# Another order of the early loads, and other slots for the first weight splits, in a fused attention and two-layer kernel

## The diff under test

The tuple `EARLY_WEIGHTS` names the slots in which weight steps 0 to 3 are split, on ScalarE and on GpSimd: 3, 6, 9, 12 become 3, 8, 14, 17 (slots 16 to 18 score no pair). In SyncE's list, weight step 0 goes behind the q and k of tile 1, and steps 1 to 4, which stood together ahead of the loads of tiles 2 to 4, are spread among them. The loads, their sizes and what each waits for stay the same.

```diff
--- before.py
+++ after.py
@@ -168,7 +168,7 @@
 PAIRS = CHUNK_UNITS // 2
 DIVIDE_LAG, T_LAG_EARLY, W_LAG_EARLY = 1, 2, 3
 EARLY_SLOTS = PAIRS + W_LAG_EARLY
-EARLY_WEIGHTS = (3, 6, 9, 12)
+EARLY_WEIGHTS = (3, 8, 14, 17)
 READY_TILES = CH // P - 1
 
 
@@ -492,16 +492,23 @@
             load_first_half(sp, q_raw, q_t, 1)
             load_v(0)
             load_v_sinks(0)
-            load_weights(0)
             load_qk(2)
             load_qk(3)
+            load_weights(0)
             load_v(1)
-            for step in range(1, RING):
-                load_weights(step)
-            for t in range(2, 5):
-                load_qk(2 * t)
-                load_qk(2 * t + 1)
-                load_v(t)
+            load_qk(4)
+            load_weights(1)
+            load_qk(5)
+            load_weights(2)
+            load_v(2)
+            load_qk(6)
+            load_qk(7)
+            load_weights(3)
+            load_v(3)
+            load_weights(4)
+            load_qk(8)
+            load_qk(9)
+            load_v(4)
             load_k_sinks(1)
             load_v_sinks(1)
             for step in range(RING, LOADED):
```

## What the kernel has to compute

```python
def _attn_ref(q, k, v, n_sink, window):      # q, k, v: (2, 8, 768, 64); n_sink 4, window 128
    scores = (1.0 / np.sqrt(D)) * np.matmul(q, k.transpose(0, 1, 3, 2))
    pos = np.arange(S)
    rel = pos[:, None] - pos[None, :]
    keep = (pos[None, :] < int(n_sink)) | ((rel >= 0) & (rel < int(window)))
    scores = np.where(keep, scores, -1000000000.0)
    a = np.exp(scores - np.max(scores, axis=-1, keepdims=True))
    a = a / (np.sum(a, axis=-1, keepdims=True) + 1e-09)
    return np.matmul(a, v)

def _moe_ref(x, w_in, w_out):                # 512 -> 2048 -> 512
    h = x @ w_in
    return (h * (1.0 / (1.0 + np.exp(-1.702 * h)))) @ w_out

def _moe2_ref(x, w_gate, w_val, w_out):      # 512 -> 1536 -> 512
    gate = 1.0 / (1.0 + np.exp(-(x @ w_gate)))
    return (gate * (x @ w_val)) @ w_out

def reference(**kwargs):
    ...
    x = attn_out.transpose(0, 2, 1, 3).reshape(B * S, H * D)      # 1536 tokens x 512
    return _moe2_ref(x=_moe_ref(x=x, **moe_kwargs), **moe2_kwargs)
```

## Where the time went without the edit

| | |
|---|---|
| time, median of 3 runs | 679.13 us (678.24 to 679.37) |
| the profiled execution, its own time | 680.7 us |
| its span in the profile | 678.9 us |
| mean granted TensorE clock | 0.995 |
| PE busy | 663.9 us (98%) |
| POOL busy | 395.4 us (58%) |
| DVE busy | 374.6 us (55%) |
| ACT busy | 366.9 us (54%) |

### One profiled run, no edit

The page is one execution under the profiler, slowest core; times in us unless marked ns, Lnnn a source line. Parts: engine busy times, 40 slices in busy tenths (PEclk is TensorE's granted clock), DMA queues, the critical chain, the costliest instruction groups (busy, mean ns, idle before and its releaser), DMA issues.

```text
span 678.9 us, 10823 instructions
## 1 busy us (share of the span) xinstructions
PE 663.9 (98%) x3562; PEld 550.0 (81%) x3562; DVE 374.6 (55%) x979; ACT 366.9 (54%) x750; POOL 395.4 (58%) x483
## 2 busy tenths in 40 slices
PE   7798999999999999999999999999999999999998
PEld 6687888888788888888888888888888888888886
DVE  7688455766445447555565542233686676545322
ACT  5698556665555456556666454344355445453431
POOL 6487456667654567665557337566708566548550
PEclk9989999999999999999999999999999999999999
DMA  6624342333232432335241212221001110223301
GB/s 181 203 79 148 143 140 94 118 116 99 105 125 94 136 98 89 114 109 187 94 141 63 93 63 94 93 94 63 31 32 63 63 62 32 94 94 124 113 12 63
DMA packets 24664, 67.13 MB, mean 99 GB/s; under 512 B 3712, under 2 KB 3712, under 8 KB 24608
## 3 DMA queue, kind: packets, MB, share of 16 engines
q1 hardware_dynamic: 24288, 65.91, 28.9%
q10 hardware_dynamic: 320, 0.52, 0.3%
HBM read 63.28 MB, written 3.15 MB: 98 GB/s over the span
## 4 chain that ended last, share of the span: by engine, by line
PE 89%; DVE 1%; ACT 0%; issue 0%; ACTq 0%
PE ps L1264 22%; PE ps L1266 22%; PE ps L1265 22%; PE ps L1347 5%; PE ps L1349 5%; PE ps L1348 5%; PE ps L1249 1%; PE ps L1251 1%; PE ps L1250 1%; PE ps L1214 1%; PE ps L1213 1%; PE ps L1223 1%; PE ps L1224 1%; PE ps L1258 1%; PE ps L1222 0%
## 5 line engine op out<-in xcount | busy, mean ns | idle before, releaser
L593 POOL TENSOR_TENSOR w_lo<-w_raw,w_hi 128x256 fp32r<-128x256 f32 x312 | 244.0, 813 | 162.2 <-ACT w_hi L659 138.3
L1264 PE MATMUL ps<-x_hi,w_hi 128*128 128x512 f32 (+2 forms) x340 | 136.8, 402 | 0.4 <-DVE x_lo L1074 0.4
L1266 PE MATMUL ps<-x_hi,w_lo 128*128 128x512 f32 (+2 forms) x340 | 131.9, 388 | 0.0
L1265 PE MATMUL ps<-x_lo,w_hi 128*128 128x512 f32 (+2 forms) x340 | 131.7, 387 | 0.0
L1066 DVE TENSOR_TENSOR g_lo<-g_raw,g_hi 128x512 fp32r<-128x512 f32 x76 | 64.9, 858 | 75.0 <-ACT g_hi L703 74.5
L659 ACT ACTIVATE w_hi<-w_raw 128x1024 fp32r<-128x1024 f32 x66 | 69.8, 1057 | 50.5 <-PE ps L1266 43.4
L608 POOL TENSOR_TENSOR w_lo<-w_raw,w_hi 128x256 fp32r<-128x256 f32 x77 | 61.8, 839 | 47.5 <-ACT w_hi L671 47.4
L995 DVE SCALAR_TENSOR_TENSOR g_raw<-g_raw,ps 128x512 f32<-128x512 f32 x60 | 41.2, 687 | 67.0 <-ACT g_raw L749 56.5
L1264 PE MATMUL ps<-g_hi,w_hi 128*128 128x512 f32 x192 | 78.0, 406 | 0.0
L1266 PE MATMUL ps<-g_hi,w_lo 128*128 128x512 f32 x192 | 75.2, 392 | 0.0
L1265 PE MATMUL ps<-g_lo,w_hi 128*128 128x512 f32 x192 | 75.1, 391 | 0.0
(11 more groups left out here) (143 smaller groups left out, 1364.0 us busy)
## 6 DMA issues: line engine op xcount, KB each, us to landing
w_raw<-in_w SPq DMA_DIRECT2D x78, 512.0 KB, 3.3
q_raw<-in_q_t SPq DMA_DIRECT2D x48, 128.0 KB, 3.5
w_raw<-in_w_joint SPq DMA_DIRECT2D x12, 512.0 KB, 3.2
k_raw<-in_k_t SPq DMA_DIRECT2D x44, 128.0 KB, 3.4
v_raw<-in_v_t SPq DMA_DIRECT2D x12, 256.0 KB, 3.6
out_x<-spare_hi SPq DMA_DIRECT2D x8, 256.0 KB, 2.2
out_x<-g_raw SPq DMA_DIRECT2D x4, 256.0 KB, 6.0
k_raw<-in_k_t ACTq DMA_DIRECT2D x4, 128.0 KB, 3.4
```

The costliest lines, as they stand in the source:

```text
L593: pool.tensor_tensor(w_lo[:, slot, at:at + part], w_raw[:, slot, at:at + part], w_hi[:, slot, at:at + part].bitcast(F32), ALU.subtract).th ...
L1264: pe.matmul(ps[:, bank, to], hi, act_hi, start=first, stop=False, skip_group_check=True)
L1265: pe.matmul(ps[:, bank, to], hi, act_lo, start=False, stop=False, skip_group_check=True)
L1266: return pe.matmul(ps[:, bank, to], lo, act_hi, start=False, stop=last, skip_group_check=True)
```

## Expected

The prediction took ScalarE to set the pace in the first 70 us, TensorE to bound after 75 us. Its terms, 6.4 + 0.8 + 0.7 + 1.0 - 1.0 = 7.9 us, took 679.1 to 671.2 us, range 669.0 to 674.5 us.

## Measured

New time over old: 0.9921, so faster.

| | before | changed |
|---|---|---|
| time, median of 4 runs | 679.25 us (678.24 to 679.91) | 673.78 us (673.71 to 673.82) |
| the profiled execution, its own time | 680.7 us | 673.71 us |
| its span | 678.9 us | 671.9 us |
| mean granted TensorE clock | 0.995 | 1.0 |

The ratio is 0.9921 (95% interval 0.9903 to 0.9938): the kernel is faster by 5.5 us. The span of the profiled execution shrinks by more, 7.0 us, because that execution of the kernel before was one of its longer ones: it lies 1.45 us above the median. The times of the kernel before spread over 1.7 us here, those of the changed kernel over 0.1 us.

A forecast was written before the change was run, and what follows sets the result against it.

The forecast's parts named there:

- The main cause: Early slots: ScalarE's 6.37 us wait for k of tile 2, queued behind weight steps 1 to 4, goes; 6.4 us saved.
- The clock: The 5 us after that wait: TensorE, granted 0.58 of its clock, has stretched slots; 0.8 us saved.
- Tile 1: First q, k of tile 1 pass ahead of weight step 0; of 1.25 us waited, 0.7 us saved.
- The splits: Two of four 1.05 us weight copies on ScalarE move later, one into idle slots; 1.0 us leaves the chain.
- ScalarE sets the pace, TensorE follows: First 70 us: ScalarE does softmax and the splits of q, k, v and weights in program order; TensorE follows.
- The small waits: ScalarE's 0.67 and 0.46 us waits return enlarged, weight step 4 lying before q, k of tile 4; 1.0 us lost net.

## Looking back

### Why the prediction was right, and where its sum was too large

The forecast was 671.2 us (669.0 to 674.5); measured were 673.78 us, in the upper part of the range. Direction and main cause were right, and the saving was 5.5 us where 7.9 us were forecast. A slot, below, is one of the 19 rounds in which the attention of the first chunk is done; a split is the making of a high and a low part.

**The main cause.** In the kernel before, ScalarE stands 6.37 us until the k of tile 2 lands, and that load lies behind 4 x 512 KB of weights in one queue. The forecast named this wait, and it is shown: with the new order of the loads alone the kernel took 674.21 us beside 679.93 us before, which is 5.7 us less, and with only the first half tile of q and k moved ahead of the weights it took 675.41 us. From issue to landing, k of the first half took 8.0 us behind the weights and 3.2 us in the changed kernel. The weights were not tried in another queue, so whether it is the place in the queue or the load on the shared DMA engines that counts is open.

**Its size.** The term of the sum was 6.4 us, read from one trace. The starts of the split of the transposed probabilities in ScalarE's timeline bound it: slots 5, 6, 8 and 17 of the kernel before,

```profile
23.29 0.58 ACT L723 ACTIVATE pt_hi<-ps 128x512 fp32r<-128x512 f32 x1
...
32.27 0.58 ACT L723 ACTIVATE pt_hi<-ps 128x512 fp32r<-128x512 f32 x1
...
38.47 0.58 ACT L723 ACTIVATE pt_hi<-ps 128x512 fp32r<-128x512 f32 x1
...
66.33 0.58 ACT L723 ACTIVATE pt_hi<-ps 128x512 fp32r<-128x512 f32 x1
```

slots 5, 6 and 17 of the changed kernel,

```profile
23.12 0.58 ACT L730 ACTIVATE pt_hi<-ps 128x512 fp32r<-128x512 f32 x1
...
25.64 0.58 ACT L730 ACTIVATE pt_hi<-ps 128x512 fp32r<-128x512 f32 x1
...
59.27 0.58 ACT L730 ACTIVATE pt_hi<-ps 128x512 fp32r<-128x512 f32 x1
```

and slots 6 and 8 of the kernel with the new order of loads and the old slots of the splits.

```profile
25.76 0.58 ACT L730 ACTIVATE pt_hi<-ps 128x512 fp32r<-128x512 f32 x1
...
32.15 0.58 ACT L730 ACTIVATE pt_hi<-ps 128x512 fp32r<-128x512 f32 x1
```

From slot 5 to slot 6 the kernel before loses 8.98 - 2.52 = 6.46 us against the changed one, of 7.06 us (66.33 - 59.27) in all. But that execution took 680.7 us, and the median was 679.25 us: 1.45 us of what its trace shows is not in the measured median. In 13 further runs the kernel before spread from 678.66 to 680.84 us, while the new order of loads alone spread from 674.10 to 674.23 us in 4. That the stretch with the wait is where the spread comes from fits this, but is not shown; only two of those waits are seen in traces (6.37 us at 680.7 us, and 5.84 us at 679.51 us in the kernel with the old loads and moved splits). Taking the wait of a long execution from the median of all is the largest error of the sum.

**The clock.** The forecast gave 0.8 us for TensorE's slower clock after the wait. The clock did fall, while TensorE stood still for 4.0 us; it averaged 0.58 from 35 to 40 us and was at the lower level, 1.2 GHz (0.50), from 33 to 39 us. In the changed kernel it stays at 1.00. But in the kernel before it cost nothing. Its window of 33 to 39 us shows ScalarE (the fourth busy time) busy for 5.95 of 6.00 us at a granted clock of 0.50, so ScalarE did not wait for the slower TensorE:

```profile
33.00:39.00 6.00, 5.30 (x27) 4.62 (x28) 4.65 (x18) 5.95 (x18) 5.76 (x8) 0.50 0.25 90
```

From slot 6 to slot 8, with a split of weights in slot 6 in both kernels, ScalarE took 38.47 - 32.27 = 6.20 us at the lower clock, and 32.15 - 25.76 = 6.39 us with the new loads at the full one. This is no rule for the stage. In the kernel with the old loads and the moved splits, slot 6 has no split of weights, ScalarE comes to slot 8 sooner, and there it stands 0.55 us. The four transposes that it splits next end just then, at 37.55 us; they take 1.06 us at the lower clock and 0.60 us at the full one. That they are what it waits for is read from these times, since its row names no releaser (first row of the kernel before, at full clock, then two of the kernel with moved splits):

```profile
28.64 0.60 PE L1234 MATMUL ps<-ident,probs_n 128*128 128x128 f32 x4
```

```profile
36.49 1.06 PE L1234 MATMUL ps<-ident,probs_n 128*128 128x128 f32 x4
...
37.63 0.60 ACT L723 ACTIVATE pt_hi<-ps 128x512 fp32r<-128x512 f32 x1 [0.55 <-issue]
```

The Trainium skill (TensorE: Matmul & The Clock Gate, "HAM oscillation — how this bites in real kernels") tells that a wait for DMA lets the clock fall and adds a penalty to the work behind it; the fall is in both traces, a penalty only in the second.

**Tile 1.** The forecast counted 0.7 us for q and k of tile 1 ahead of weight step 0. With step 0 back in front the changed kernel took 673.94 us, 0.16 us more, which its spread of 0.56 us does not tell from nothing; in the traces the two kernels split the transposed probabilities of slot 3 at 16.90 and 16.92 us. ScalarE got the data of tile 1 a microsecond sooner than in the kernel before (11.88 instead of 12.93 us) and then waited 1.41 us instead of 1.05 us for transposes, ahead of which TensorE itself stood 1.06 us for probabilities that VectorE had not normalised.

**The splits.** The forecast let 1.0 us leave ScalarE's chain, on the step "ScalarE sets the pace, TensorE follows". That step was wrong. With 4.0 us of copies added on ScalarE in ten slots the changed kernel grew by 0.9 us, with 3.6 us added on VectorE by 2.4 us. So a split of 1.05 us moved off a slot is worth a fraction. Measured, across sessions: 0.4 us (674.21 to 673.78 us), in which two waits for loads of 0.84 and 0.33 us went too. (The forecast also spoke of two of the four splits as moved; three are, and one of them leaves the scored slots.)

**The small waits.** In the kernel before, ScalarE waits 0.67 us for v of tile 3 and 0.46 us for k of tile 4; these waits were to return enlarged, a loss of 1.0 us. They vanished: in the changed kernel ScalarE waits for no load after tile 1. With the old slots of the splits but the new order of loads they are there (0.33 and 0.84 us), so it is the later splits that took them away; the forecast counted only that ScalarE arrives sooner, and overlooked GpSimd. The load of v of tile 3 waits until GpSimd has split the v before it, and holds the q and k behind it; with a split of weights in slot 9, GpSimd spends 2.8 us on that first, and v goes out at 44.76 us instead of 41.97 us. The rows, first two of the kernel with the old slots of the splits, then one of the changed kernel:

```profile
41.20 2.83 POOL L600 TENSOR_TENSOR w_lo<-w_raw,w_hi 128x256 fp32r<-128x256 f32 x4
...
44.76 0.33 SPq L450 DMA_DIRECT2D v_raw<-in_v_t  x1
```

```profile
41.97 0.33 SPq L450 DMA_DIRECT2D v_raw<-in_v_t  x1
```

**The sum.** By the trace: 0.2 (up to slot 5) + 6.5 (the wait) + 0.4 (all after slot 6) = 7.1 us, and less 1.45 us for the long execution, 5.6 us; measured 5.5 us. That these two agree is bookkeeping and no check, since the 1.45 us are the distance from that execution to the median. The 0.2 us is there with step 0 back in front too (slot 5 at 23.11 us beside 23.29 us), so it is not the term for tile 1. After slot 17 nothing is given back. That the forecast lay within its range has some luck in it: 0.8 us for the clock, 0.7 us for tile 1 and most of the 1.0 us for the splits were not there, and the 1.0 us that it took off for enlarged waits was not lost either.

### What to carry to other kernels

A bulk prefetch that nobody needs for a while did harm here by going into the queue ahead of a small load that an in-order engine needed next; look in the trace for a load whose time to landing is long, and at what was issued just before it. Before work moved off the busiest engine of a stage is counted in full, ask whether a second engine is as full, and whether the execution that the trace holds is a typical one of the spread. Here the spread of the times fell with the wait, from 2.2 us over 13 runs to 0.1 us over 4; with only half a tile moved ahead it stayed at 2.7 us over 4. In the two traces with such a wait, the slower clock behind it cost time only where ScalarE then waited for TensorE.

### What the hardware showed that was not expected

The half clock of TensorE (0.58 over 5 us) right behind the wait did not lengthen the slots of the kernel before at all (6.20 us beside 6.39 us), while in the kernel with only the splits moved ScalarE stood 0.55 us for transposes at that clock. The execution times of the kernel with its queue full of weights spread by 2.2 us over 13 runs, those of the changed kernel by 0.1 us over 4.
